# Retention states accumulated undecayed in PSUM, two heads per matmul, decay applied at the output copy

## The chip, the cores and the metric

The kernel runs on one core of a Trainium2 chip. The metric is the device time of one execution in microseconds (us), lower is better. The engines are PE (TensorE), DVE (VectorE), ACT (ScalarE), POOL (GpSimd) and SP (SyncE, here the issuer of nearly all DMAs).

## What is computed

Three stages in fp32, 4 sequences of 768 tokens each, 8 heads of 64:

```python
# 1: attention with a decayed state, per batch b and head h
gamma = 1.0 - 2.0 ** (-5.0 - np.arange(H))
for t in range(S):
    state = gamma * state + outer(k[t], v[t])      # 64 x 64 per head
    y[t] = scale * q[t] @ state
# 2: x (3072, 512) -> h = x @ w_in (512, 2048); g = elu(h); g @ w_out (2048, 512)
# 3: h = x @ w_in (512, 1024); solu = h * softmax(h); layer norm without bias, times g_ln;
#    then @ w_out (1024, 512)
```

## The kernel before, in words

**Attention.** The 768 tokens of a sequence are cut into 6 chunks of C = 128. A step `s` (12 of them, `NS`) treats the same chunk of two sequences, called `one` = 0 and 1 (`step_chunks`, L34). Within a chunk the work is done in parallel: scores `k q` of all 8 heads, masked to the causal half, times `v`; what came before the chunk enters through the 64x64 state of each head, times `q`. The decay is put into the operands: `q` is multiplied by gamma^(t+1) (`decay_q` on POOL, L447), `v` by gamma^-(t+1) (`decay_v` on ACT, L1085, 8 small activations), and the state by gamma^128 per chunk. PE runs, per step:

- `scores` (L546): 16 fp32 matmuls, 64 rows x 128 columns of weights, 128 columns moving, two head rows of the array at a time;
- `key_values` (L564), in all but the last chunk of a sequence: 16 matmuls of 128 rows x 64 columns of weights, 64 columns moving, the heads `hh` and `HH + hh` in the two column halves; each is a sum over one chunk alone, in PSUM bank 6;
- `values` (L578): 16 matmuls of 128 x 64 weights, 128 columns moving, into banks 4 and 5;
- in the same function, in all but the first chunk, state times q (L596): 16 matmuls of 64 x 64 weights, 128 columns moving, one in each quarter of the array.

An fp32 matmul is two passes in the trace, each with its own weight load, so 16 matmuls are 32 instructions there. `skip_group_check` and `start` govern whether a matmul adds to what is in PSUM.

The state goes around through two other engines: DVE's `sum_state` (L807) adds PSUM's bank 6 to the decayed state of before, POOL's `decay_state` (L453) multiplies by gamma^128 into a double buffer, PE waits for `state_done`. DVE also masks the scores (`apply_mask`, L798, two of 128x1024 per step). ACT's `attended` (L1093) copies the step's output out of PSUM in two activations of 128x512. SP loads q, v, k and natural k per step, four DMAs of 512 KB, three steps ahead (`load_step`, L323), each waiting for the end of the step whose buffers it takes.

**The two feed-forward stages.** Each fp32 product there is three fp32r products of high and low parts. Stage 2 runs in 3 blocks (`blk`) of 8 pairs (`i`; `n` counts all 24). A pair is 7 partial products (`up_pair`, L614: Strassen's scheme in Winograd's form), whose sums DVE forms (`keep_u2`, `keep_sum`), with `keep_p1` (L1167) on ACT as the first copy out of PSUM. Stage 3 runs in 12 pairs of 128-token tiles, again with 7 products a pair (`opening_products`, `middle_products`, `last_products`, L675 to L697), then the softmax and norm per tile on DVE (`solu_max`, `solu_product`, `solu_spread`, `solu_variance`, `solu_normalise`, L973 to L1016), `solu_exp` on ACT, `rstd` on POOL, transposes on PE (`norm_transposes`, L737), the split of the transposed tile in `normalised_hi` (ACT, L1241) and `normalised_lo` (DVE, L963), and `solu_down` (L747).

**What sets the order.** Nothing schedules: every engine's order is the order of the calls in its own block, written by hand, and an engine waits at a semaphore with all behind it. The passage from stage 2 to 3 is on DVE L1020 to L1076 with p = 0, on ACT L1272 to L1300 with p = 0, on POOL L528 to L535. The first pair of stage 2 has exceptions for n == 0 (L916, L1199).

## Time and profile before

| | us |
|---|---|
| median of 3 runs (lowest, highest) | 846.46 (846.24, 847.91) |
| the profiled execution | 846.25 |
| its span (first to last instruction) | 844.5 |
| PE busy | 832.6 (99% of the span) |
| DVE busy | 551.6 (65%) |
| ACT busy | 418.6 (50%) |
| POOL busy | 391.9 (46%) |
| moved by DMA | 73.57 MB |

The profiled execution took 846.25 us; 1.75 us of it lie around the span. Attention takes the first 77 us of the span, stage 2 the time to about 580, stage 3 the rest. A matmul's row gives its own duration from issue to the modelled end, so neighbouring rows overlap; the pace of PE is read from the distance of starts. The granted clock of PE is 1.00 (2.4 GHz) in all 40 slices of the page.

### The profile page before, as it was taken

The page shows a single profiled execution, that of the slowest core. Times are in us where ns is not written, and L with a number is a line of the kernel's source. Part 1 is how long each engine was busy: PE and PEld are TensorE (multiplying, and loading weights), DVE is VectorE, ACT ScalarE, POOL GpSimd, SP SyncE. Part 2 cuts the span into 40 slices and gives each one's busy share as a digit, 9 for nine tenths or more (in the row PEclk, how much of TensorE's full clock was granted, in tenths as well). Part 3 has the DMA queues.
Part 4 walks back from the last instruction along what each step waited for, and adds up shares of the span by engine and source line. Part 5 has one row for each costly group of instructions (what it writes and reads, how often), then busy time and mean ns, then how long its engine had stood idle before and what let it go on. Part 6 is the DMA issues. An engine that isn't in the chain of part 4 may idle for free.

```text
span 844.5 us, 12593 instructions
## 1 busy us (share of the span) xinstructions
PE 832.6 (99%) x4853; PEld 690.6 (82%) x4853; DVE 551.6 (65%) x848; ACT 418.6 (50%) x678; POOL 391.9 (46%) x447
## 2 busy tenths in 40 slices
PE   8999999999999999999999999999999999999998
PEld 6898788888888888888888888887878888888886
DVE  3687767767634555575455555888877777777773
ACT  4685666565435555553455554653334433334422
POOL 3687766754025575710367570654353334344200
PEclk9999999999999999999999999999999999999999
DMA  9999400105012010140201003512011111111001
GB/s 352 403 398 339 174 26 27 48 26 178 1 33 67 26 50 26 57 142 1 75 26 51 25 26 99 158 59 85 25 50 50 50 50 49 40 51 50 25 14 50
DMA packets 49499, 73.57 MB, mean 87 GB/s; under 512 B 3232, under 2 KB 23968, under 8 KB 49184
## 3 DMA queue, kind: packets, MB, share of 16 engines
q1 hardware_dynamic: 49008, 72.69, 25.1%
q8 instruction: 39, 0.64, 0.3%
q14 instruction: 20, 0.16, 0.1%
q10 hardware_dynamic: 432, 0.07, 0.1%
HBM read 55.98 MB, written 16.78 MB: 86 GB/s over the span
## 4 chain that ended last, share of the span: by engine, by line
PE 91%; DVE 5%; DMA 1%; ACT 1%; SPq 1%; issue 0%; POOL 0%; DVEq 0%; ACTq 0%
PE ps L656 10%; PE ps L657 10%; PE ps L660 10%; PE ps L609 9%; PE ps L611 9%; PE ps L610 9%; PE ps L757 5%; PE ps L758 5%; PE ps L759 5%; PE ps L668 4%; PE ps L670 4%; PE ps L669 4%; PE ps L586 2%; PE ps L743 2%; PE ps L561 2%; DMA k<-units_dram 1%
## 5 line engine op out<-in xcount | busy, mean ns | idle before, releaser
L479 POOL TENSOR_TENSOR u_lo<-u_raw,u_hi 128x256 fp32r<-128x256 f32 x168 | 141.9, 878 | 192.9 <-ACT u_hi L1113 192.9
L657 PE MATMUL ps<-g_hi,wd_lo 128*128 128x512 f32 x384 | 149.4, 389 | 0.0
L656 PE MATMUL ps<-g_hi,wd_hi 128*128 128x512 f32 x384 | 149.4, 389 | 0.0
L660 PE MATMUL ps<-g_lo,wd_hi 128*128 128x512 f32 x384 | 149.4, 389 | 0.0
L609 PE MATMUL ps<-x_hi,u_hi 128*128 128x512 f32 x336 | 131.3, 391 | 0.8 <-ACT p L1171 0.8
L610 PE MATMUL ps<-x_hi,u_lo 128*128 128x512 f32 x336 | 130.8, 389 | 0.0
L611 PE MATMUL ps<-x_lo,u_hi 128*128 128x512 f32 x336 | 130.7, 389 | 0.0
L474 POOL TENSOR_TENSOR u_raw<-u_raw 128x256 f32<-128x256 f32 x96 | 88.6, 923 | 16.7 <-DMA u_raw<-w_dram 10.8
L660 PEld LDWEIGHTS ps<-g_lo,wd_hi 128*128 128x128 f32 x384 | 72.1, 188 | 15.0
L656 PEld LDWEIGHTS ps<-g_hi,wd_hi 128*128 128x128 f32 x384 | 72.1, 188 | 15.0
L657 PEld LDWEIGHTS ps<-g_hi,wd_lo 128*128 128x128 f32 x384 | 72.1, 188 | 14.9
L518 POOL TENSOR_TENSOR u_lo<-x_raw,u_hi 128x256 fp32r<-128x256 f32 x84 | 66.2, 821 | 22.6 <-ACT u_hi L1228 22.6
L757 PE MATMUL ps<-wd_hi,n_hi 128*128 128x512 f32 x192 | 75.8, 395 | 0.2 <-DVE n_lo L967 0.2
L609 PEld LDWEIGHTS ps<-x_hi,u_hi 128*128 128x128 f32 x336 | 63.1, 188 | 15.3 <-ACT p L1171 1.9
L759 PE MATMUL ps<-wd_hi,n_lo 128*128 128x512 f32 x192 | 74.8, 390 | 0.0
L758 PE MATMUL ps<-wd_lo,n_hi 128*128 128x512 f32 x192 | 74.8, 389 | 0.0
L611 PEld LDWEIGHTS ps<-x_lo,u_hi 128*128 128x128 f32 x336 | 63.1, 188 | 13.1
L610 PEld LDWEIGHTS ps<-x_hi,u_lo 128*128 128x128 f32 x336 | 63.1, 188 | 12.9
L668 PE MATMUL ps<-x_hi,u_hi 128*128 128x512 f32 x168 | 66.9, 398 | 0.0
L524 POOL TENSOR_TENSOR stats<-stats,minus_half 128x1 f32<-128x1 f32 x24 | 13.2, 551 | 115.5 <-DVE stats L1005 115.5
L670 PE MATMUL ps<-x_hi,u_lo 128*128 128x512 f32 x168 | 65.6, 391 | 0.0
L669 PE MATMUL ps<-x_lo,u_hi 128*128 128x512 f32 x168 | 65.4, 389 | 0.0
(87 smaller groups left out, 1486.2 us busy)
## 6 DMA issues: line engine op xcount, KB each, us to landing
u_raw<-w_dram SPq DMA_DIRECT2D x24, 512.0 KB, 3.5
q<-units_dram SPq DMA_DIRECT2D x12, 512.0 KB, 6.5
v<-units_dram SPq DMA_DIRECT2D x12, 512.0 KB, 7.5
k<-units_dram SPq DMA_DIRECT2D x12, 512.0 KB, 8.2
x_between<-x SPq DMA_DIRECT2D x24, 256.0 KB, 2.7
x_raw<-x_between SPq DMA_DIRECT2D x12, 512.0 KB, 3.5
out_dram<-y_sb SPq DMA_DIRECT2D x24, 256.0 KB, 2.0
kn<-units_dram SPq DMA_DIRECT2D x10, 512.0 KB, 8.9
```

The lines of the kernel that those rows point to most:

```text
L479: nc.gpsimd.tensor_tensor(u_lo[n % 2][:, o, :], u_raw[n % 2][:, o, :], u_hi[n % 2][:, o, :].bitcast(f32), ALU.subtract).then_inc(ul_done, 1)
L609: nc.tensor.matmul(bank, hi, x_hi[:, b, k, :], start=(first and k == 0), stop=False, skip_group_check=True)
L610: nc.tensor.matmul(bank, lo, x_hi[:, b, k, :], start=False, stop=False, skip_group_check=True)
L611: done = nc.tensor.matmul(bank, hi, x_lo[:, b, k, :], start=False, stop=(k == 1), skip_group_check=True)
L656: nc.tensor.matmul(ps[:, bank + m, :], hi, g_hi[:, no % 3, :], start=(f == 0), stop=False)
L657: nc.tensor.matmul(ps[:, bank + m, :], lo, g_hi[:, no % 3, :], start=False, stop=False)
L660: last = nc.tensor.matmul(ps[:, bank + m, :], hi, g_lo[:, no % 3, :], start=False, stop=(f == NF1 - 1))
L668: nc.tensor.matmul(bank, x_h, hi, start=(first and k == 0), stop=False, skip_group_check=True)
L670: done = nc.tensor.matmul(bank, x_l, hi, start=False, stop=(k == 1), skip_group_check=True)
L757: nc.tensor.matmul(bank, n_hi[:, par, f, :], hi, start=(f == 0), stop=False)
L758: nc.tensor.matmul(bank, n_hi[:, par, f, :], lo, start=False, stop=False)
L759: last = nc.tensor.matmul(bank, n_lo[:, par, f, :], hi, start=False, stop=(f == NF2 - 1))
```

## The change

1. **States without decay.** `v` is now scaled with the position in the whole sequence, gamma^-(128 c + t + 1), so that states of all chunks can be added as they are. `key_values` accumulates over the chunks in PSUM (`start` only at a sequence's first), in banks 6 and 7. `sum_state` and `decay_state` go. DVE's `copy_state` takes their place: two copies of 64 partitions x 512 out of PSUM, into one of two block-diagonal buffers, which POOL zeroes once. `attended` multiplies by gamma^(128 c), a factor for each partition and head pair, in four activations of 128x256 for two of 128x512.
2. **Two heads to a product.** The weights are now laid out so that heads `hh` and `HH + hh` are neighbours. `key_values` is 8 matmuls of 128x128 weights and 128 columns moving (the off-diagonal 64x64 blocks come out and are not used), state times q is 8 matmuls of 128x128 with the block-diagonal state. `values` keeps its 16 matmuls, now in the order of pairs.
3. **One table DMA** in place of three small ones on ACT.
4. **First pair of stage 2.** For n == 0, ACT's `keep_p1(1)` comes ahead of `split_g_hi`, DVE's `keep_u2(1)` ahead of `split_g_lo`.
5. **Passage from stage 2 to 3.** DVE does product, spread and variance of tile 0 ahead of the copies of stage 2's last block; all of tiles 1 to 3 is written out in a new order; ACT does `solu_exp(1)` ahead of `evacuate` and `split_x2_hi(2)` after; `solu_exp(2)` moves ahead of `normalised_hi(1)`; POOL does `rstd(0)` ahead of `split_x2_lo(2)`.

The weights' and inputs' layouts on the host follow part 2. The order of SP's DMAs is as before. The diff, cut to its core:

```diff
 POOL
+            for part in state:
+                nc.gpsimd.memset(part.rearrange("p n h c -> p (n h c)"), 0.0).then_inc(state_zeroed, 1)
-            def decay_state(s):
-                pool.wait_ge(state_summed, kvs(s + 1))
...
 PE, key_values
-                pe.wait_ge(state_summed, kvs(s))
+                pe.wait_ge(state_copied, 2 * kvs(s))
                 for one in range(2):
                     k, v = kn_sb[slot][:, one, :], v_sb[slot][:, one, :]
                     for hh in range(HH):
-                        for h in (hh, HH + hh):
-                            c = slice(h * D, (h + 1) * D)
-                            last = nc.tensor.matmul(ps_kv[rows(h), one, hh, :], k[:, c], v[:, c], start=True, stop=True,
-                                                    skip_group_check=True)
+                        c = slice(hh * P, (hh + 1) * P)
+                        last = nc.tensor.matmul(ps_state[:, one, hh, :], k[:, c], v[:, c],
+                                                start=(s % NC == 0 and hh == 0), stop=True, skip_group_check=True)
 PE, values
                 if s % NC > 0:
-                    pe.wait_ge(state_done, kvs(s))
+                    pe.wait_ge(state_copied, 2 * kvs(s))
                     for one in range(2):
-                        for pair in range(2):
-                            for half in range(2):
-                                for odd in range(2):
...
+                        for hh in range(HH):
+                            last = nc.tensor.matmul(ps_y_pair(one, hh), state[s % 2][:, one, hh, :],
+                                                    q_sb[slot][:, one, hh * C:hh * C + C],
+                                                    start=False, stop=True, skip_group_check=True)
 DVE
-            def sum_state(s):
...
+            def copy_state(s):
                 dve.wait_ge(kv_done, kvs(s + 1))
+                dve.wait_ge(state_zeroed, 2)
+                if s >= 1:
+                    dve.wait_ge(att_done, s)
+                for r in (slice(0, D), slice(D, P)):
+                    nc.vector.tensor_copy(state[(s + 1) % 2][r, :, :, r], ps_state[r, :, :, r]).then_inc(state_copied, 1)
 ACT, attended
-                    nc.scalar.activation(to, ps_y_all(one), ACT.Copy).then_inc(att_copied, 1)
+                    copied = nc.scalar.activation(to, ps_y_both(hh), ACT.Copy, scale=y_decay[:, at:at + 1])
 ACT, first pair
+                if n == 0:
+                    keep_p1(1)
                 act.wait_ge(g_done, quads(n, G21))
                 split_g_hi(down_no(blk, 0, 2 * i + 1), e21)
-                if n == 0:
-                    keep_p1(1)
 DVE, passage
+            solu_product(0)
+            solu_spread(0)
+            solu_variance(0)
             evacuate(NBLK - 1, 1)
-            solu_product(0)
+            solu_normalise(0)
             dve.wait_ge(p1_copied, 2)
             add(u2[:, :], 1, U2, kept, Y, P6)
-            solu_spread(0)
-            solu_variance(0)
-            solu_normalise(0)
...
```

PE's order in attention, from the first step on (q, k, kn, v, A are SBUF tiles of that name, ps is PSUM; x16 are 16 matmuls, before):

```order
L561 MATMUL ps<-q_81,k_84 128x128 x16
L574 MATMUL ps<-v_90,kn_87 64x64 x16
L586 MATMUL ps<-A_93,v_90 64x128 x16
L561 MATMUL ps<-q_82,k_85 128x128 x16
L574 MATMUL ps<-v_91,kn_88 64x64 x16
L586 MATMUL ps<-A_94,v_91 64x128 x16
L596 MATMUL ps<-q_82,state 64x128 x16
```

The same place in the changed kernel:

```order
L552 MATMUL ps<-q_79,k_82 128x128 x16
L566 MATMUL ps<-v_88,kn_85 128x128 x8
L580 MATMUL ps<-A_91,v_88 64x128 x16
L552 MATMUL ps<-q_80,k_83 128x128 x16
L566 MATMUL ps<-v_89,kn_86 128x128 x8
L580 MATMUL ps<-A_92,v_89 64x128 x16
L587 MATMUL ps<-q_80,state_103 128x128 x8
```

The order of the four kinds is the same; the second and the fourth have half the matmuls, of the full 128x128.

DVE's order at the passage from stage 2 to 3 (L978 is a maximum, L876 the copies of stage 2's last result, L985 the product of tile 0, L946 a sum of stage 3's products, L995 to L1016 spread to normalise), before:

```order
L978 TENSOR_REDUCE stats_55<-h_109 128x1
L980 TENSOR_SCALAR stats_55<-stats_55 128x1
L876 COPY x_1_80<-ps 128x512 x2
L985 TENSOR_TENSOR e_110<-e_110,h_109 128x1024
L946 TENSOR_TENSOR u_77<-p_76,ps 128x512
L991 TENSOR_SCALAR stats_54<-stats_54 128x1
L993 RECIPROCAL stats_54<-stats_54 128x1
L995 BN_STATS bn_56<-e_110 128x6 x2
L1002 TENSOR_TENSOR stats_54<-stats_54 128x1
L1003 BN_AGGR mv_58<-bn_56 128x2
L1005 TENSOR_SCALAR stats_54<-mv_58,stats_54 128x1
L1012 TENSOR_TENSOR stats_54<-stats_54 128x1
```

And in the changed kernel:

```order
L971 TENSOR_REDUCE stats_53<-h_107 128x1
L973 TENSOR_SCALAR stats_53<-stats_53 128x1
L978 TENSOR_TENSOR e_108<-e_108,h_107 128x1024
L984 TENSOR_SCALAR stats_52<-stats_52 128x1
L986 RECIPROCAL stats_52<-stats_52 128x1
L988 BN_STATS bn_54<-e_108 128x6 x2
L995 TENSOR_TENSOR stats_52<-stats_52 128x1
L996 BN_AGGR mv_56<-bn_54 128x2
L998 TENSOR_SCALAR stats_52<-mv_56,stats_52 128x1
L866 COPY x_1_78<-ps 128x512 x2
L1005 TENSOR_TENSOR stats_52<-stats_52 128x1
L1007 TENSOR_SCALAR stats_52<-mv_56,stats_52 128x1
```

The two copies come behind the variance of tile 0, and the sum `u` behind its normalise.

ACT's order in the first pair of stage 2 (L1151 is an exponential, L1160 `split_g_hi`, L1171 `keep_p1`), before:

```order
L1149 ACTIVATE e<-p_76 128x512
L1151 ACTIVATE e<-e 128x512
L1160 ACTIVATE g_hi<-e 128x512
L1171 ACTIVATE p_76<-ps 128x512
L1149 ACTIVATE e<-stash 128x512
```

And in the changed kernel:

```order
L1147 ACTIVATE e<-p_74 128x512
L1149 ACTIVATE e<-e 128x512
L1169 ACTIVATE p_74<-ps 128x512
L1158 ACTIVATE g_hi<-e 128x512
L1147 ACTIVATE e<-stash 128x512
```

The copy of pair 1's first product comes ahead of the split of pair 0's last.

## Rows read from the trace of the kernel before

**Rows 1.** The page: busy time by engine, and the chain that ended last.
```profile
PE 832.6 (99%) x4853; PEld 690.6 (82%) x4853; DVE 551.6 (65%) x848; ACT 418.6 (50%) x678; POOL 391.9 (46%) x447
...
PE 91%; DVE 5%; DMA 1%; ACT 1%; SPq 1%; issue 0%; POOL 0%; DVEq 0%; ACTq 0%
```

**Rows 2.** Busy times in attention: us, PE, PEld, DVE, ACT, POOL, PEclk, DMA share, GB/s.
```profile
19.80:77.07 57.27, 56.20 (x1185) 51.33 (x1185) 42.27 (x38) 41.65 (x105) 45.81 (x31) 1.00 1.06 390
```

**Rows 3.** PE's timeline, attention: start us, us, operation, [idle before <- releaser].
```profile
13.45 2.06 PE L561 MATMUL ps<-q,k 64*128 64x128 f32 x32 [0.32 <-DMA k<-units_dram]
...
19.80 2.06 PE L561 MATMUL ps<-q,k 64*128 64x128 f32 x32 [0.43 <-DMA k<-units_dram]
...
25.65 2.06 PE L561 MATMUL ps<-q,k 64*128 64x128 f32 x32
27.64 1.15 PE L574 MATMUL ps<-v,kn 128*64 128x64 f32 x32
28.62 1.92 PE L586 MATMUL ps<-A,v 128*64 128x128 f32 x32
30.46 1.10 PE L596 MATMUL ps<-q,state 64*64 64x128 f32 x32
31.50 2.06 PE L561 MATMUL ps<-q,k 64*128 64x128 f32 x32
```

**Rows 4.** Waits of the weight loads in 20:77 us: us in total, times, longest.
```profile
PEld ps L561 <- issue: 1.5, 9, 0.2
PEld ps L596 <- issue: 1.5, 9, 0.2
```

**Rows 5.** Instructions by line, 20:76 us: weight loads of attention, busy us, mean ns.
```profile
L561 PEld LDWEIGHTS ps<-q,k 64*128 64x128 f32 x318 | 18.5, 188 | 1.5 <-issue 1.5
```

**Rows 6.** PE's timeline around the first transposes of stage 3.
```profile
584.40 0.39 PE L669 MATMUL ps<-x_lo,u_hi 128*128 128x512 f32 x1
584.63 0.39 PE L670 MATMUL ps<-x_hi,u_lo 128*128 128x512 f32 x1
586.43 1.06 PE L743 MATMUL ps<-ident,e 128*128 128x128 f32 x8 [1.42 <-DVE e L1016]
587.25 0.48 PE L668 MATMUL ps<-x_hi,u_hi 128*128 128x512 f32 x1
```

**Rows 7.** DVE's and ACT's timelines in the step at 26 to 32 us.
```profile
26.86 2.36 DVE L805 TENSOR_TENSOR A<-ps,causal 128x1024 f32<-128x1024 f32 x2 [2.90 <-PE ps L561]
29.13 0.68 DVE L814 TENSOR_TENSOR state_sum<-ps,state 128x512 f32<-128x512 f32 x1
...
31.64 1.09 ACT L1102 ACTIVATE x_raw<-ps 128x512 f32<-128x512 f32 x2 [0.47 <-PE ps L596]
```

**Rows 8.** PE's, then ACT's timeline in the first pair of stage 2.
```profile
92.13 0.39 PE L611 MATMUL ps<-x_lo,u_hi 128*128 128x512 f32 x1
93.35 0.50 PE L609 MATMUL ps<-x_hi,u_hi 128*128 128x512 f32 x1 [0.83 <-ACT p L1171]
...
92.72 0.58 ACT L1171 ACTIVATE p<-ps 128x512 f32<-128x512 f32 x1
```

**Rows 9.** DVE's timeline at the passage, around the first transposes.
```profile
576.18 0.15 DVE L980 TENSOR_SCALAR stats<-stats 128x1 f32<-128x1 f32 x1
578.25 1.29 DVE L876 COPY x<-ps 128x512 f32<-128x512 f32 x2 [1.92 <-PE ps L660]
579.46 1.71 DVE L985 TENSOR_TENSOR e<-e,h 128x1024 f32<-128x1024 f32 x1
...
584.04 0.21 DVE L1005 TENSOR_SCALAR stats<-mv,stats 128x1 f32<-128x1 f32 x1
...
585.36 0.81 DVE L1016 TENSOR_SCALAR e<-e,stats 128x1024 f32<-128x1024 f32 x1
```

**Rows 10.** PE's timeline around the third transposes of stage 3.
```profile
612.37 0.39 PE L670 MATMUL ps<-x_hi,u_lo 128*128 128x512 f32 x1
614.06 1.06 PE L743 MATMUL ps<-ident,e 128*128 128x128 f32 x8 [1.30 <-DVE n_lo L967]
```

More of the change, by code:

```diff
@@ L145, in build @@
                     for s, at in enumerate(y_at)}
-        state = place("state", 2 * 512, f32, P1_AT)[:, :].rearrange("p (s n h c) -> p s n h c", s=2, n=2, h=HH)
-        state_sum = place("state_sum", 512, f32, U2_AT)
+        state = [place(f"state{s}", 2 * HH * P, f32, at)[:, :].rearrange("p (n h c) -> p n h c", n=2, h=HH)
+                 for s, at in enumerate((P1_AT, E_AT))]
         q_decay = place("q_decay", HH * C, f32, U3_AT)
@@ L584, in values @@
                     pe.wait_ge(masked, 2 * s + 1 + one)
-                    for h in range(H):
-                        last = nc.tensor.matmul(ps_y(one, h), v_sb[slot][:, one, h * D:(h + 1) * D], A[s % 2][:, one, h, :],
-                                                start=(one == 0 and h % HH < 2), stop=(s % NC == 0), skip_group_check=True)
+                    for hh in range(HH):
+                        for h in (hh, HH + hh):
+                            c = slice(hh * P + D * (h // HH), hh * P + D * (h // HH) + D)
+                            last = nc.tensor.matmul(ps_y(one, h), v_sb[slot][:, one, c], A[s % 2][:, one, h, :],
+                                                    start=(one == 0 and hh % 2 == 0), stop=(s % NC == 0),
+                                                    skip_group_check=True)
                 if s % NC > 0:
-                    pe.wait_ge(state_done, kvs(s))
+                    pe.wait_ge(state_copied, 2 * kvs(s))
                     for one in range(2):
-                        for pair in range(2):
-                            for half in range(2):
-                                for odd in range(2):
-                                    h = HH * half + 2 * pair + odd
-                                    hh = h % HH
-                                    last = nc.tensor.matmul(ps_y(one, h), state[rows(h), s % 2, one, hh, :],
-                                                            q_sb[slot][rows(h), one, hh * C:hh * C + C],
-                                                            start=False, stop=True, skip_group_check=True)
+                        for hh in range(HH):
+                            last = nc.tensor.matmul(ps_y_pair(one, hh), state[s % 2][:, one, hh, :],
+                                                    q_sb[slot][:, one, hh * C:hh * C + C],
+                                                    start=False, stop=True, skip_group_check=True)
                 last.then_inc(att_done, 1)
@@ L849, in _ @@
                 if s % NC < NC - 1:
-                    sum_state(s)
+                    copy_state(s)
                 for i in {4: (0,), 5: (1, 2), 6: (3,)}.get(s, ()):
@@ L1088, in decay_v @@
                 for h in range(H):
-                    c = slice(h * D, (h + 1) * D)
-                    last = nc.scalar.activation(v[:, :, c], v[:, :, c], ACT.Copy, scale=v_decay[:, h:h + 1])
+                    c, at = slice(h * D, (h + 1) * D), s % NC * H + h
+                    last = nc.scalar.activation(v[:, :, c], v[:, :, c], ACT.Copy, scale=v_decay[:, at:at + 1])
                 last.then_inc(v_decayed, 1)
@@ L1095, in attended @@
                 act.wait_ge(att_done, s + 1)
-                for one, n in enumerate(step_chunks(s)):
-                    blk, half, at = place_of(n)
-                    if blk == 0:
-                        to = x_raw[:, 2 * half:2 * half + 2, :, at * C:(at + 1) * C]
-                    else:
-                        to = y_out_sb[s][:, one, :].rearrange("p (b k t) -> p b k t", b=2, k=2)
-                    nc.scalar.activation(to, ps_y_all(one), ACT.Copy).then_inc(att_copied, 1)
+                for hh in range(HH):
+                    if s < CB:
+                        to = x_raw[:, hh // 2:hh // 2 + 3:2, hh % 2, s * C:(s + 1) * C]
+                    else:
+                        to = y_out_sb[s][:, :, hh * C:(hh + 1) * C]
+                    at = s % NC * HH + hh
+                    copied = nc.scalar.activation(to, ps_y_both(hh), ACT.Copy, scale=y_decay[:, at:at + 1])
+                    if hh % 2 == 1:
+                        copied.then_inc(att_copied, 1)
             def wd_split_hi(f):
```

133 lines of the change are left out of this document (63 added, 70 removed).

## The prediction, on record before the changed kernel ran

> **What bounds the kernel now.** I read the page first: PE is busy 99% of the span and makes up 91% of the chain that ended last, DVE 5% [rows 1]. So what counts is PE's own time, and the few gaps in it. Then attention by itself, because the DMA rows there are also full: between 19.80 and 77.07 us PE is busy 56.20 of 57.27 us, while the DMA share is 1.06 [rows 2]. Two resources stand close together; which one sets the pace is told by who waits. PE's timeline has waits for the k load only before the second and third step, 0.32 and 0.43 us, and from 25.65 on the groups follow each other without one [rows 3]. PE is the bound there, DMA just under it. DVE, ACT and POOL are busy 42.27, 41.65 and 45.81 of the 57.27 us [rows 2] and wait for PE or for loads.
>
> The step at 25.65 us, read by the distance of starts [rows 3]: scores 1.99 us (25.65 to 27.64), `key_values` 0.98, `values` 1.84, state times q 1.04, together 5.85. Each group is 32 passes. The scores' passes run two side by side (upper and lower rows), those of the state four side by side.
>
> **The change, part by part.**
>
> *Two heads to a product (PE).* `key_values` and state times q go from 16 matmuls to 8, 16 passes each, but a pass now takes the whole array and nothing runs beside it. What does such a pass take? The trace of before has no fp32 product of 128x128 with 128 columns. Three rows bound it. The scores stream the same 128 columns and load the same 128 columns of weights, 188 ns a load [rows 5], and 16 pairs take 1.99 us; 0.2 of that is the change of array shape before them, where the weight loads pause with nothing to wait for [rows 4]: (1.99 - 0.2) / 16 = 0.112 us. The transposes have 128x128 in fp32 and 128 columns: 8 in 0.82 us, 0.103 each (586.43 to 587.25) [rows 6], the lower bound. The upper: an fp32r product of 512 columns comes every 0.23 us (584.40 to 584.63) [rows 6], against 0.213 for 512 columns at the granted 2.4 GHz, so a full weight load may cost 0.017 us that isn't hidden; 128 columns of fp32 at two cycles each are 0.107, together 0.124. I take 0.112, from the nearest row in data type, columns and load.
>
> A group is then 16 x 0.112 = 1.79 us, and each is followed by a change of shape, as both neighbours have another one. `key_values` had none behind it before, since `values` has its shape (128x64). I take 0.15 us for a change, between none (lower bound) and the 0.2 of [rows 4]. So 1.94 us a group: `key_values` +0.96, state times q +0.90. Each is in 10 of the 12 steps: 10 x 1.86 = **+18.6 us**. With 0.103 and no change it is 10 x (2 x 1.65 - 2.02) = +12.8, with 0.124 and 0.2 it is 10 x (2 x 2.18 - 2.02) = +23.4. The halved number of instructions gives nothing, as columns and weight columns set the pace.
>
> *What of it is slack.* The waits for k before the second and third step (0.32 + 0.43 [rows 3]) shrink when PE comes later: **-0.75**. After that there is nothing to hide it under.
>
> *The state's way round.* `sum_state` (0.68 us on DVE [rows 7]) becomes two copies of 512 elements each, some 1.36 us as an estimate from the same row; POOL's decay goes. PE never waited for the state, so what goes is worth 0. What comes must stay hidden: `copy_state` waits for `key_values`, ends some 1.5 us later, and is needed by state times q only after `values` (1.84 us), and by the next `key_values` after the next scores. DVE has room: 42.27 us busy in 57.27 before [rows 2], some 49 in 74 now. 0, with up to +0.2 a step if the copy is late.
>
> *`attended`.* Two activations of 128x512, 1.09 together [rows 7], become four of 128x256; half the elements and the same overhead, an estimate of 1.6 in all. ACT gains 6 us of work in a stretch that grows by 18 and in which it had 15 idle [rows 2]: 0. The next `values`, which waits for it, comes some 3.9 us after the end of a step. The memsets of the state on POOL (2 x 128x1024) lie in the wait for the first q, the one table DMA in the wait for v: 0.
>
> *First pair.* PE's starts stand 1.22 us apart at 92.13, by ACT's `keep_p1(1)` at 92.72, which was queued behind `split_g_hi` [rows 8]. What it copies is the first product of its pair, two products ahead of the gap; moved ahead, the copy is done before PE arrives. 1.22 less the usual 0.23: **-1.0** (bounds -1.0 and 0).
>
> *Passage.* PE has two holes: before the first transposes 584.63 to 586.43, 1.80 - 0.23 = 1.57 us, waiting for `normalise` of tile 0 [rows 6]; before the third 612.37 to 614.06, 1.69 - 0.23 = 1.46 us, waiting for `normalised_lo`, which DVE had queued behind tile 3's normalise [rows 10]. In the new order DVE uses its idle time from 576.3 to 578.25 for tile 0; product to variance took 579.46 to 584.25 with a sum among them of 0.6 [rows 9], so 4.2 us: done at 580.5. Copies (1.2) and normalise (1.2) end by 583, before PE's 584.9: the first hole goes. In the second, tiles 2 and 3 are finished while PE is in `solu_down`: it goes too. But `normalised_lo(1)` now stands behind product and spread of tile 2, and `solu_down(1)` waits for it: an estimate by the same durations has it some 0.6 us late. Together -1.57 - 1.46 + 0.6 = **-2.4**, bounds -3.0 and 0.
>
> *Sum*: 846.25 (the profiled execution; 0.21 under the median) + 18.6 - 0.75 - 1.0 - 2.4 = **860.7 us**.
>
> **A rule that is weighed.** The transposes run one pass per 0.103 us [rows 6]. The Trainium skill, TensorE: Matmul & The Clock Gate, section Back-to-back issue gap, has about 81 ns per matmul in a stream with N=128, loads included. By that, the groups would be 16 x 0.081 + 0.15 = 1.45 us, and the sum 846.25 + 8.7 - 0.75 - 3.4 = 850.8. No pass of 128 columns over the full array comes that close to the next in these rows, so it gets 4%.
>
> **The rivals.**
>
> *A full pass takes 0.053 us* (one column a cycle at 2.4 GHz), and what looks like two side by side is one behind the other. For: the fp32r products do run 512 columns in 0.23 [rows 6]. Against: the transposes' 0.103, and the state's passes come 32 to 1.04 us, 0.033 each, below 0.053, so that some do run side by side [rows 3]. Then a group is 16 x 0.053 + 0.15 = 1.0 us, as now, and only the mended gaps count: 846.25 - 0.1 - 3.4 = 842.7, faster. It decides from the point where a pass takes under 0.067 us (10 x (32 x 0.067 + 0.3 - 2.02) = 4.15 = all gains). 5%.
>
> *Attention is bound by its loads.* The DMA share of 1.06 [rows 2] speaks for it; then PE's added time would fall into waits. Against: no wait in [rows 3] after 20 us. 842.9, faster. 3%.
>
> *The weight loads are not hidden in a full array.* Then each pass is 0.188 [rows 5] + 0.107 = 0.30 us, a group 4.9, and the time 846.25 + 77.8 - 4.2 = 920. Against: the transposes and the fp32r products load 128x128 and come 0.103 and 0.23 apart [rows 6]. 2%. The Trainium skill, same page, section The mechanism, speaks for this one: a weight load overlaps a running matmul only when its row group differs, which in a full array it never does. By that rule these two rows could not be as they are.
>
> **How the numbers follow.** The forecast has 86%. Its ends: 846.25 + 12.8 - 0.75 - 1.0 - 3.0 = 854.3, and 846.25 + 23.4 - 0.75 = 868.9 with no gain from either reorder. Both ends need all terms at their bounds, so 855 to 867 holds some 82% in all, leaving out the small cases on both sides. Under 0.2% (1.7 us) a measurement of this kernel tells nothing. Slower by more: the forecast less 1%, plus 4% and 2%: 91%. Faster: 5% and 3%. Within 0.2%: 1%.
>
> **What would show it.** In the profile of the changed kernel: matmuls of `key_values` and of state times q at a distance of about 0.11 us, 16 passes each; a step of 7.7 us in place of 5.85; PE's busy time up by 16 to 18 us; attention's end near 94 us; the DMA share there down to about 0.8; no wait for ACT p in the first pair; at most one short wait of PE around the passage, for `n_lo`. Wrong if the step stays near 6 us (passes of 0.05 us, or loads as the bound), if PE waits for DVE's state copy in each step, or if the holes of the passage stand elsewhere in stage 3.

## The result, and the profile after

| us | before | after |
|---|---|---|
| median (lowest to highest) | 846.38 (846.24 to 847.91, 4 runs) | 864.02 (862.94 to 864.49, 4 runs) |
| ratio, with its 95% interval | | 1.0192 (1.0174 to 1.0211) |
| the profiled execution | 846.25 | 864.49 |
| its span | 844.5 | 862.7 |

The change makes the kernel slower by 1.9%, 17.6 us between the medians. The forecast was 860.7, with 855 to 867 as its range. The profiled execution, 864.49 us, lies 3.8 us above it; where these went is told further down.

The busy times on the page of the changed kernel answer to [rows 1]; PE makes up 92% of its chain that ended last:

```profile
PE 853.2 (99%) x4533; PEld 711.1 (82%) x4533; DVE 561.9 (65%) x858; ACT 423.8 (49%) x702; POOL 380.3 (44%) x439
```

PE has 320 instructions fewer and is busy 20.6 us longer. The span grew by 18.2 us, so all that was lost is PE's own time, and some idle time went away besides. The forecast had named 16 to 18 us more for PE, attention's end near 94 us and a DMA share near 0.8; the profile has 20.6, 97.5 and 0.88. Attention by itself (PE, PEld, DVE, ACT, POOL, granted clock, DMA share, GB/s), against [rows 2]:

```profile
19.85:97.64 77.79, 76.74 (x962) 71.14 (x962) 53.01 (x49) 44.76 (x120) 37.22 (x24) 1.00 0.88 295
```

PE is as full as before (76.74 of 77.79 us), while the DMA share fell from 1.06 to 0.88: the same bytes in a longer time. The rest of attention follows from PE's timeline, which answers to [rows 3]:

```profile
8.36 3.64 PE L552 MATMUL ps<-q,k 64*128 64x128 f32 x32 [2.19 <-DMA k<-units_dram]
11.93 2.06 PE L566 MATMUL ps<-v,kn 128*128 128x128 f32 x16
...
23.66 2.06 PE L552 MATMUL ps<-q,k 64*128 64x128 f32 x32
25.64 2.05 PE L566 MATMUL ps<-v,kn 128*128 128x128 f32 x16
27.63 1.97 PE L580 MATMUL ps<-A,v 128*64 128x128 f32 x32
29.52 2.05 PE L587 MATMUL ps<-q,state 128*128 128x128 f32 x16
31.51 2.06 PE L552 MATMUL ps<-q,k 64*128 64x128 f32 x32
...
95.71 2.05 PE L587 MATMUL ps<-q,state 128*128 128x128 f32 x16
97.52 0.47 PE L600 MATMUL ps<-x_hi,u_hi 128*128 128x512 f32 x1
```

By the distance of starts a step is now 1.98 for the scores, 1.99 for `key_values` (0.98 before), 1.89 for `values` (1.84) and 1.99 for state times q (1.04): 7.85 us in place of 5.85. No group of this step carries a wait, so no other engine has a part in the two microseconds that it gained. The first group of scores is another matter: it took 3.57 us (8.36 to 11.93) where all the later ones take 1.98.

The granted clock around that first group, 6 to 12 us, of the changed kernel, in the columns of the row above:

```profile
6.00:12.00 6.00, 3.81 (x34) 3.42 (x33) 1.78 (x2) 2.44 (x8) 1.03 (x1) 0.72 1.03 387
```

And of the kernel before, the same stretch:

```profile
6.00:12.00 6.00, 4.50 (x83) 3.77 (x83) 3.50 (x5) 2.45 (x8) 1.03 (x1) 1.00 1.05 400
```

The mean granted clock was 0.72 in one and 1.00 in the other: in the profiled execution of the changed kernel part of these 6 us ran at 1.2 GHz, after PE had stood idle for 2.19 us before k came. That is 3.57 - 1.98 = 1.6 us. The second run of the same kernel, below, shows that they come and go without the change.

Waits of PE in the changed kernel (us in total, times, longest; left out are the start's and two for `A` of 0.5 each, which the kernel before has too, and one of 0.3 for `e` near the end):

```profile
PE ps L552 <- DMA k<-units_dram: 2.2, 1, 2.2
...
PE ps L600 <- ACT p L1169: 0.8, 1, 0.8
PE ps L748 <- DVE n_lo L960: 0.7, 2, 0.5
```

The waits for k before the second and third step are gone (one is left, for the first). In the passage, PE's timeline where the first transposes and then the first `solu_down` behind the sums stand, for [rows 6] and [rows 10]:

```profile
605.08 0.39 PE L661 MATMUL ps<-x_hi,u_lo 128*128 128x512 f32 x1
605.30 1.03 PE L734 MATMUL ps<-ident,e 128*128 128x128 f32 x8
...
617.93 0.39 PE L661 MATMUL ps<-x_hi,u_lo 128*128 128x512 f32 x1
618.77 0.50 PE L748 MATMUL ps<-wd_hi,n_hi 128*128 128x512 f32 x1 [0.46 <-DVE n_lo L960]
```

The first transposes follow at the usual 0.22 us, and the hole of 1.69 before the third ones is gone too. In their place stands one hole of 0.84 for `n_lo`, 0.62 over the usual distance.

One wait is not where the forecast had everything settled: `L600 <- ACT p`. It isn't the one of [rows 8], since pair 1's is gone. It stands one pair later, before pair 2 of stage 2 (the third):

```profile
127.50 0.39 PE L602 MATMUL ps<-x_lo,u_hi 128*128 128x512 f32 x1
128.70 0.50 PE L600 MATMUL ps<-x_hi,u_hi 128*128 128x512 f32 x1 [0.81 <-ACT p L1169]
```

1.20 us between starts, 0.97 over the usual 0.23. The kernel before has no such hole. What ACT did ahead of that copy:

```profile
118.84 1.71 ACT L1111 ACTIVATE u_hi<-u_raw 128x1792 fp32r<-128x1792 f32 x1 [1.85 <-POOL u_raw L468]
...
128.07 0.58 ACT L1169 ACTIVATE p<-ps 128x512 f32<-128x512 f32 x1
```

ACT stood 1.85 us at the split of the weights' sums, with everything behind it, among it `keep_p1(2)` at 128.07. POOL, which makes those sums, had itself waited 2.10 us for the load `u_raw`:

```profile
115.29 3.52 POOL L468 TENSOR_TENSOR u_raw<-u_raw 128x256 f32<-128x256 f32 x4 [2.10 <-DMA u_raw<-w_dram]
```

And SP had issued that load behind 14 others:

```profile
100.43 7.65 SPq L356 DMA_DIRECT2D wd_raw<-w_dram  x14
108.13 0.49 SPq L352 DMA_DIRECT2D u_raw<-w_dram  x1
```

Stage 2 starts at 97.52 here and at 77.07 before, so the load was issued 10.6 us into stage 2, against 9.6 before (86.63):

```profile
79.48 7.10 SPq L354 DMA_DIRECT2D wd_raw<-w_dram  x14
86.63 0.43 SPq L350 DMA_DIRECT2D u_raw<-w_dram  x1
```

The first theory was therefore: the loss is the two heads to a product alone, 2.0 us a step, and part 4's gain has moved into a new hole whose cause is the late load. The rivals: the undecayed scheme itself costs something (a state or an output that comes late); the pass is slow by its streamed columns and not by its weights; the new hole comes from ACT's longer `attended`, or would have been there without part 4.

### The profile page after: what moved, and what is told of

The parts are those of the page before. It is cut to its first block, busy times and chain, and to the rows that moved or that the text cites. A ratio compares the mean times of both kernels' runs of the same rounds, so it can differ in the third digit from the quotient of the medians.

```text
span 862.7 us, 11968 instructions
## 1 busy us (share of the span) xinstructions
PE 853.2 (99%) x4533; PEld 711.1 (82%) x4533; DVE 561.9 (65%) x858; ACT 423.8 (49%) x702; POOL 380.3 (44%) x439
## 4 chain that ended last, share of the span: by engine, by line
PE 92%; DVE 3%; DMA 2%; ACT 1%; SPq 1%; issue 1%; POOL 0%; DVEq 0%; ACTq 0%; POOLq 0%
PE ps L647 10%; PE ps L651 10%; PE ps L648 10%; PE ps L600 8%; PE ps L602 8%; PE ps L601 8%; PE ps L748 4%; PE ps L749 4%; PE ps L750 4%; PE ps L659 4%; PE ps L661 4%; PE ps L660 4%; PE ps L552 3%; PE ps L580 3%; PE ps L587 2%; PE ps L566 2%
## 5 line engine op out<-in xcount | busy, mean ns | idle before, releaser
L600 PE MATMUL ps<-x_hi,u_hi 128*128 128x512 f32 x336 | 131.3, 391 | 0.8 <-ACT p L1169 0.8
L600 PEld LDWEIGHTS ps<-x_hi,u_hi 128*128 128x128 f32 x336 | 63.1, 188 | 15.1 <-ACT p L1169 1.9
```

The costliest lines, as they stand in the source:

```text
L600: nc.tensor.matmul(bank, hi, x_hi[:, b, k, :], start=(first and k == 0), stop=False, skip_group_check=True)
```

## The experiments

All were timed beside the kernel before, which had a median of 847.79, 847.85 and 847.48 us in the three batches (the first comparison had 846.38). The batches ran on three different chips, so times are compared by their ratios to the kernel before, and small differences by the traces. "The hole" is always the distance of two starts on PE less the usual 0.23.

### Part 4 undone

```diff
 ACT
-                if n == 0:
-                    keep_p1(1)
                 act.wait_ge(g_done, quads(n, G21))
                 split_g_hi(down_no(blk, 0, 2 * i + 1), e21)
+                if n == 0:
+                    keep_p1(1)
```

and the same for `keep_u2(1)` and `split_g_lo` on DVE, with the wait in `keep_u2` that went with it.

> The changed kernel with the first pair of stage 2 in the order of before (keep_p1(1) behind split_g_hi, keep_u2(1) behind split_g_lo). Theory A, the gap is only moved: PE waits about 1.0 us for ACT p at the second pair again, the gap at the third pair (1.20 us between starts in the changed kernel) goes, and the time is that of the changed kernel within 0.3 us. Theory B, the reorder is worth its 1.0 us and the gap at the third pair has another cause: both gaps are there, and the time is 1.0 us above the changed kernel.

866.08 us (863.71 to 866.9), ratio 1.0213 (1.0196 to 1.023), not set apart from the changed kernel by its interval. The trace tells more, PE's timeline:

```profile
112.98 0.39 PE L602 MATMUL ps<-x_lo,u_hi 128*128 128x512 f32 x1
114.25 0.50 PE L600 MATMUL ps<-x_hi,u_hi 128*128 128x512 f32 x1 [0.88 <-ACT p L1166]
...
129.16 0.39 PE L602 MATMUL ps<-x_lo,u_hi 128*128 128x512 f32 x1
130.98 0.50 PE L600 MATMUL ps<-x_hi,u_hi 128*128 128x512 f32 x1 [1.44 <-ACT p L1166]
```

Both holes are there: 1.04 in the second pair, as before, and 1.59 in the third, larger than with part 4. So neither expectation holds as written. What is shown is that the hole in the third pair doesn't come from part 4. What part 4 is worth here is not: by holes it would be 2.63 - 0.97 = 1.7 us, but in this execution the load `u_raw` was late by itself.

```profile
117.11 4.00 POOL L468 TENSOR_TENSOR u_raw<-u_raw 128x256 f32<-128x256 f32 x4 [3.47 <-DMA u_raw<-w_dram]
```

SP issued it 10.6 us into stage 2 (108.58 less 97.98), as in the changed kernel, yet POOL could start on it only at 19.1 us in place of 17.8 (115.29 less 97.52), and took 0.5 longer. That accounts for most or all of the 1.59, so an estimate of part 4's worth from these rows is at most some 0.3 us.

### Part 5 undone

The order of DVE, ACT and POOL at the passage as before, among it:

```diff
 DVE
+            evacuate(NBLK - 1, 1)
             solu_product(0)
+            dve.wait_ge(p1_copied, 2)
+            add(u2[:, :], 1, U2, kept, Y, P6)
             solu_spread(0)
             solu_variance(0)
-            evacuate(NBLK - 1, 1)
             solu_normalise(0)
...
```

> The changed kernel with the passage from stage 2 to 3 as before on DVE, ACT and POOL. If the new passage gives what the prediction counts, the two holes of about 1.8 and 1.7 us between PE's starts return before the first and third transposes, the hole of 0.85 us goes, and the time is 2.4 us above the changed kernel. If PE's later arrival (attention is longer) has changed the passage, it is less.

867.12 us (866.83 to 868.63), ratio 1.0233 (1.022 to 1.0247). Its waits of PE:

```profile
PE ps L734 <- DVE e L1009: 1.7, 2, 1.4
PE ps L734 <- DVE n_lo L960: 1.3, 1, 1.3
```

The holes of [rows 6, 10] are back (1.80 and 1.68 between starts), the one before `solu_down(1)` is gone. By the holes that is 1.57 + 1.45 - 0.62 = 2.4 us; by the medians 2.65 over the changed kernel's second run below (864.47, 1.0183 to 1.0219, just apart from this one's interval). The two ran on different chips, and all four executions here had the lower mean clock of 0.998, against two of four there, so the holes are the better measure. Part 5 is worth what was forecast.

### Attention of before, parts 4 and 5 kept

The kernel before, with the new orders of parts 4 and 5 alone:

```diff
 ACT
+                if n == 0:
+                    keep_p1(1)
                 act.wait_ge(g_done, quads(n, G21))
                 split_g_hi(down_no(blk, 0, 2 * i + 1), e21)
-                if n == 0:
-                    keep_p1(1)
 POOL
+            rstd(0)
             split_x2_lo(2)
-            rstd(0)
```

> The kernel before with the new order of the first pair and of the passage alone. If all of the loss is in attention, this is faster than before by 2.4 us (passage) plus 0 (first pair, if the gap moves on to the third pair) or plus 1.0 (if the gap goes): 844.0 or 843.0 us. The attention step stays at 5.85 us.

845.12 us (843.7 to 847.65, 12 runs), ratio 0.9969 (0.9957 to 0.998): faster than before by little, but clear of noise. A step takes 5.85 us again. The third pair has a hole of 0.50 here too, so part 4 alone turns the 1.0 of the second pair into half a microsecond saved. With part 5's 2.4 that is 2.9, against 2.7 between the medians.

### States undecayed, but one head to a product

Part 1 without part 2: PSUM sums without decay, factor at the output, and the halves and quarters of the array that the kernel before used. Parts 3, 4 and 5 stay.

```diff
 PE, key_values and state times q
-                        c = slice(hh * P, (hh + 1) * P)
-                        last = nc.tensor.matmul(ps_state[:, one, hh, :], k[:, c], v[:, c],
+                        for h in (hh, HH + hh):
+                            c = slice(hh * P + D * (h // HH), hh * P + D * (h // HH) + D)
+                            last = nc.tensor.matmul(ps_state[rows(h), one, hh, rows(h)], k[:, c], v[:, c],
...
+                                    last = nc.tensor.matmul(ps_y(one, h), state[s % 2][rows(h), one, hh, rows(h)],
```

> The changed kernel with the states still summed in PSUM without decay and the decay at the output copy, but each head a matmul of its own, in the quarters and halves of the array that before used (16 matmuls each for key_values and state times q). Theory A, the full-array passes are the loss: the step returns to 5.85 us, and the time to before's less the passage's 2.4 us, 844 us. Theory B, the undecayed scheme costs too (two DVE copies, four ACT activations, accumulation in PSUM): the step stays above 5.85 us, and the time above 846.4 us.

847.0 us (844.01 to 851.11, 12 runs), ratio 0.9995 (0.9981 to 1.001). PE's timeline of one step:

```profile
25.93 2.06 PE L550 MATMUL ps<-q,k 64*128 64x128 f32 x32
27.92 1.15 PE L564 MATMUL ps<-v,kn 128*64 128x64 f32 x32
28.90 1.92 PE L577 MATMUL ps<-A,v 128*64 128x128 f32 x32
30.75 1.10 PE L587 MATMUL ps<-q,state 64*64 64x128 f32 x32
```

Every group has the distance of [rows 3], to 0.01 us: 5.85 a step. The whole 2.0 us a step belong to part 2. The median lies 1.9 us over the run before it, whose step is the same, and the intervals are just apart. Its three runs at a mean clock of 1.000 took 844.01, 844.26 and 845.56, the nine others (0.995 to 0.998) 846.03 and more. But ten of the twelve runs before it were under 1.000 too, and took from 843.9 us on, so the clock alone doesn't explain the 1.9. The traces have one difference: the hole in the third pair is 0.75 here and 0.50 there. The rest stays open; the last two runs below ask again.

### The changed kernel again

> The changed kernel itself, on the chip and beside the runs of before that the next three have. Step of attention 7.85 us as in its first profile; one hole between PE's starts of about 1.2 us at the third pair of stage 2 and of 0.85 us in the passage; 17 to 18 us above before.

864.47 us (863.02 to 866.74), ratio 1.0201 (1.0183 to 1.0219). The profiled execution took 863.02. Here the clock was 1.00 from 6 to 12 us, and the first scores took their 2.0 us. Set beside the 864.49 of the first profile this shows the 1.6 us at the start to be the execution's and not the kernel's. The step is 7.85, the third pair's hole 0.95.

### The load of `u_raw(2)` ahead of six of the fourteen

```diff
 SP
             for f in range(2, NF1):
                 load_wd(f)
+                if f == 9:
+                    load_u(2)
...
-                    if NFP * blk + i + 2 < NU:
+                    if 2 < NFP * blk + i + 2 < NU:
                         load_u(NFP * blk + i + 2)
```

> The changed kernel with one DMA moved on SP: the load of the third pair's weights (u_raw of n = 2) goes out after 8 of the 14 loads of w_out instead of after all. Theory A, the hole at the third pair comes from that load, which lands late behind w_out (115.29 us, when POOL's sums start; ACT's split waits 1.85 us for them, and keep_p1 with all of ACT behind it): the hole goes or shrinks under 0.3 us, and the time is 0.9 us below the changed kernel. Theory B, the hole is the length of DVE's and ACT's own chain (H21, exponent, activate): it stays at 1.2 us and the time is the same.

862.18 us (861.71 to 863.44), ratio 1.0174 (1.016 to 1.0187): 2.3 us under the run above by the medians, with intervals that just overlap. The profiled execution took 862.09, 0.93 less than the one above, as against a hole of 0.95; the clock at the start was 1.00 in both. SP's, POOL's and ACT's timelines:

```profile
104.82 0.33 SPq L352 DMA_DIRECT2D u_raw<-w_dram  x1
...
111.98 4.36 POOL L470 TENSOR_TENSOR u_raw<-u_raw 128x256 f32<-128x256 f32 x4
...
116.37 1.71 ACT L1113 ACTIVATE u_hi<-u_raw 128x1792 fp32r<-128x1792 f32 x1 [0.56 <-POOL u_raw L470]
```

POOL takes the sums without a wait, ACT waits 0.56 for 1.85, and PE has no wait for `ACT p` any more. The late load is the cause of the hole, and the rival of a longer chain on ACT and DVE is out.

### `attended` in two copies

Two activations of 128x512 as before the change. This kernel leaves out the factor of the second head pair of each bank and uses that of the first for both.

```diff
-                for hh in range(HH):
+                for b in range(2):
...
-                    copied = nc.scalar.activation(to, ps_y_both(hh), ACT.Copy, scale=y_decay[:, at:at + 1])
+                    at = s % NC * HH + 2 * b
+                    nc.scalar.activation(to, ps[:, 4 + b, :].rearrange("p (n k t) -> p n k t", n=2, k=2), ACT.Copy,
+                                         scale=y_decay[:, at:at + 1]).then_inc(att_copied, 1)
```

> The changed kernel with attended in two activations of 128x512 again (the factor of the second head pair of each bank is left out, that of the first used for both). The prediction costed the four at nothing. If that holds, attention's step stays at 7.85 us and the time is that of the changed kernel. Rival, it costs behind attention: SP's last store and with it the loads of w_out and of the third pair start 0.5 us earlier here, and the hole at the third pair shrinks by as much (1.2 to 0.7).

864.34 us (862.63 to 867.97), ratio 1.0208 (1.0189 to 1.0228), no difference in the medians. In attention nothing moved: 7.85 a step. Behind it, SP began with the weights for `w_out` 2.61 us into stage 2 (98.58 against 95.97) in place of 2.92 (99.15 against 96.23). So 0.3 us of SP's lateness comes from the four smaller copies of the last step, whose stores SP issues first. Whether the hole shrinks with it is not shown: it is 0.68 here, but without this edit it is anything from 0.68 to 0.97 (0.97 and 0.95 in the two profiles of the changed kernel, 0.68 with part 5 undone, 0.73 and 0.70 in the next run and in the one with 16 warming matmuls). The forecast costed `attended` at 0. That holds for attention, and behind it for PE as far as these runs can tell.

### `key_values` with half the columns streamed

128x128 weights as in the change, 64 columns of v moving in place of 128. This kernel leaves out the states of the upper heads and uses those of the lower for both; DVE's copies read the same 64 columns twice.

```diff
-                        last = nc.tensor.matmul(ps_state[:, one, hh, :], k[:, c], v[:, c],
+                        last = nc.tensor.matmul(ps_state[:, one, hh, 0:D], k[:, c], v[:, hh * P:hh * P + D],
```

> The changed kernel whose key_values stream 64 columns instead of 128 against the same 128x128 weights (the states of the upper heads are left out, those of the lower used for both). What sets the 0.112 us of a pass? If the streamed columns do (two cycles each): passes of about 0.06 us, key_values 1.1 instead of 1.98 us, 9 us less in all, 855. If the weight load of 128 columns does: passes stay at 0.11, the time within 0.5 us of the changed kernel.

865.56 us (862.53 to 867.04), ratio 1.0206 (1.0186 to 1.0227). PE's timeline, first the group, then the same group in two short windows, each of which shows the passes in it from its first one on:

```profile
24.29 2.00 PE L566 MATMUL ps<-v,kn 128*128 128x64 f32 x16
26.22 1.97 PE L580 MATMUL ps<-A,v 128*64 128x128 f32 x32
...
24.56 0.50 PE L566 MATMUL ps<-v,kn 128*128 128x64 f32 x3
24.67 0.50 PE L566 MATMUL ps<-v,kn 128*128 128x64 f32 x3
```

And the weight loads of that group, then those of `values` in the changed kernel (busy us, mean ns, idle before):

```profile
L566 PEld LDWEIGHTS ps<-v,kn 128*128 128x128 f32 x128 | 14.9, 191 | 1.0
L580 PEld LDWEIGHTS ps<-A,v 128*64 128x64 f32 x348 | 18.8, 137 | 2.7 <-issue 1.4 <-DVE A L796 0.4
```

Half the streamed columns make the group 1.93 in place of 1.99 us, where a pass paced by its columns alone would have made it some 1.1. The passes still come 0.11 us apart, and the load is the same as in the changed kernel, whose row is this one to the digit. So with 128 columns of weights a pass takes 0.112 us, whether 64 or 128 columns stream. That doesn't make the load the only pace: `values` has 64 columns of weights, a load of 137 ns in place of 191, and 128 columns moving, and its passes, two side by side, still take 1.84 us for 16 pairs [rows 3], 0.11 each. Only where both are 64, in `key_values` of before, does a pair take 0.06 (0.98 us for 16). The forecast's row, the scores, has 128 of both and could not tell them apart. The Trainium skill, TensorE: Matmul & The Clock Gate, section LDWEIGHTS, has the load's time go with its columns, columns over 1.2 in ns; an estimate from that is 107 ns for 128 and 53 for 64. The difference of the two rows here, 54 ns, agrees, and 0.112 between passes is near the 107; the loads' own durations, 191 and 137, are longer.

### One head to a product, but in two quarters

The change's layout, with tiles of 64 rows and 64 columns for state times q where head `hh` takes the upper rows and left columns and head `HH + hh` the lower rows and right columns; two of the array's quarters stay unused. `key_values` has 64 columns of weights again, one matmul per head.

```diff
 PE, state times q
...
-                            last = nc.tensor.matmul(ps_y_pair(one, hh), state[s % 2][:, one, hh, :],
-                                                    q_sb[slot][:, one, hh * C:hh * C + C],
...
+                                    last = nc.tensor.matmul(ps_y(one, h), state[s % 2][rows(h), one, hh, rows(h)],
+                                                            q_sb[slot][rows(h), one, hh * C:hh * C + C],
...
```

> The changed kernel with a matmul for each head again, but its new places kept: key_values in 16 matmuls of 128x64 (left and right half of the array in turn), state times q in 16 of 64x64, whose rows and columns both follow the same half, so only two of the four quarters of the array are used. If tiles run side by side only where they are different parts of the array: key_values back to 0.98 us, state times q stays at 1.9 (16 pairs of 0.11), step 6.9 us, 9 us below the changed kernel: 855. If a 64x64 matmul is cheap wherever it lies: step 5.85 us and 845.

854.61 us (853.66 to 858.24), ratio 1.0092 (1.0074 to 1.0109). PE's timeline:

```profile
21.50 1.96 PE L591 MATMUL ps<-q,state 64*64 64x128 f32 x32
23.40 2.06 PE L552 MATMUL ps<-q,k 64*128 64x128 f32 x32
25.38 1.15 PE L566 MATMUL ps<-v,kn 128*64 128x64 f32 x32
26.36 1.92 PE L580 MATMUL ps<-A,v 128*64 128x128 f32 x32
```

`key_values` is back at 0.98 us: its weights are 64 columns wide, and two such passes go side by side. State times q takes 1.90, hardly less than the 1.99 of the full array, while the same tiles spread over all four quarters take 1.04 [rows 3]. Its gain came from four passes at a time, not from small tiles.

### Three more matmuls ahead of the first load

`WARM` is the number of bf16 matmuls on zeros that PE runs before the first k is there.

```diff
-WARM = 13
+WARM = 16
```

> The changed kernel with 16 warming matmuls instead of 13 ahead of the first scores. In its first profile PE stood idle from about 6.3 to 8.4 us and the first scores took 3.64 us in place of 2.06, at a granted clock of 0.72 in 6 to 12 us. Theory, the idle time let the clock fall, in some executions: with 16 the first scores always take 2.06 us, the profile's clock is 1.00, and the median falls by up to 1.6 us with less scatter between runs. Rival, the fall is not from the idle time: nothing changes, or PE starts later by the added matmuls.

862.91 us (862.45 to 865.1), ratio 1.0187 (1.0172 to 1.0203). PE's wait for the first k fell to 1.25 us, and the first scores took their usual time (8.85 to 10.84).

The median is 1.6 us under that of the changed kernel's second run, but they come from two chips and their intervals overlap, and 13 often kept the clock too. Of the eleven profiles with `WARM` = 13 (the two of before and after the change, and nine of the runs here) six had a granted clock of 1.00 in the first scores and five less. In the five PE had waited 2.06, 2.19, 2.39, 2.77 and 3.25 us for k; in the six 1.50, 1.62, 1.71, 1.79, 1.85 and, out of line, 2.74. The three profiles with 16 all kept it, at waits of 1.25, 2.10 and 1.18 us. So the loss goes with a long wait in most cases, and with 13 the kernel before is exposed to it as well. The worth of 16 is likely but not shown; it does no harm.

### Both attentions, with everything that helped

Parts 4 and 5, the earlier load and `WARM` = 16, once with the attention of before:

> Attention as in the kernel before, with the new order of the first pair and of the passage, the third pair's load earlier, and 16 warming matmuls. Step 5.85 us, no hole over 0.5 us from stage 2's start to the passage: 0.9 us below the version without the earlier load (845.1 on another chip), and up to 1 us for the clock: 843 to 844 us, 0.4% below before. It is not, if the holes move on again.

and once with the undecayed states in four quarters:

> The same, but with the undecayed states summed in PSUM, a head to a matmul in the old quarters. It frees POOL of 16 us and costs DVE and ACT 7 and 5, none of which PE waits for: the time of the version with before's attention within 0.3 us. If the scheme had a gain or loss of its own, this pair shows it.

843.56 us (843.01 to 845.32), ratio 0.9956 (0.9943 to 0.9969), and 843.6 us (843.48 to 844.73), ratio 0.9959 (0.9947 to 0.9971). Both beat the kernel before and the changed one, and they are alike to 0.04 us. So the undecayed scheme (with part 3, which was never tried alone) costs nothing and brings nothing where the third pair's load is early and the clock is kept. Neither profile has a wait of PE in stage 2. What made the 1.9 us between the two attentions in the first batch is not shown; 0.25 of it was the hole in the third pair, which the earlier load removes.

## Why the prediction was right, and where it wasn't

**The bound.** PE's own time, not loads: right. The rival in which attention waits for its loads (842.9) is out by the DMA share of 0.88 and the lack of waits after 20 us.

**The pass.** 0.112 us was taken from the scores, with 0.103 and 0.124 as ends. The changed kernel shows it directly. Three short windows in the group of `key_values` at 25.64, each listing the passes in it from its first one on, and one at the end of attention:

```profile
26.98 0.50 PE L566 MATMUL ps<-v,kn 128*128 128x128 f32 x3
27.09 0.50 PE L566 MATMUL ps<-v,kn 128*128 128x128 f32 x3
27.20 0.50 PE L566 MATMUL ps<-v,kn 128*128 128x128 f32 x3
...
97.16 0.61 PE L587 MATMUL ps<-q,state 128*128 128x128 f32 x4
```

The starts are 0.11 apart. The pass was right. A group takes 1.98 to 1.99 us, 16 x 0.112 is 1.79, so a change of shape costs 0.19 to 0.20, as the forecast had read from the scores, and the 0.15 that it then took was too little, within its bounds. One half of it lies at the end of the group: the last pass starts at 27.42 (27.20 and two more), `values` at 27.63, 0.21 later. The other lies at its start: 26.98 is the twelfth pass, 1.34 us after the first, where eleven distances make 1.23. The last group of attention takes only 1.81 us (95.71 to 97.52) because stage 2 behind it uses the full array too: of the four passes from 97.16 the last starts at 97.49, 0.03 before stage 2. The Trainium skill, TensorEngine Tiling (Array Packing), section Key Properties, says that a change of mode drains the engine. The 0.2 us here agree with it, though no run takes the drain by itself. What was missed in the steps: `key_values` +1.0 where +0.96 was forecast, state times q +0.95 where +0.90, and `values` 0.05 us longer, which had been left alone; ten of each make +1.4. Against that stand the last group's missing change of shape (0.2) and 0.15 more slack than forecast (below). As a check on the sum, from the end of the first scores to stage 2 the changed kernel takes 97.52 - 11.93 = 85.59 us. The one before takes 66.84 (77.07 less 10.23, the end of its first scores at 8.24 + 1.99). The difference, 18.75, stands against 18.6 - 0.75 = 17.85 in the forecast: 0.9 short.

**The rival passes.** 0.053 us a pass (842.7) fell with the first group of `key_values`, and so did 0.30 (920). The 0.081 that gave 850.8 is not seen in the fp32 passes over the full array; even with 64 streamed columns they come 0.11 apart. The Trainium skill, TensorE: Matmul & The Clock Gate, section The mechanism, has the rule that this takes another row group; every such pass contradicts it, and the measurement decides. The same section of the Trainium skill names a second way, a background weight buffer; the trace is in keeping with it, but can't show the buffer.

**Slack.** -0.75 for the waits for k in the second and third step: both are gone, as forecast. By the distance of starts they were worth 0.9: `values` before the second scores took 2.24 us (11.21 to 13.45) in place of 1.84, state times q before the third 1.54 (18.26 to 19.80) in place of 1.04.

**The state's way round.** 0 was right, and by the margin that the forecast had worked out. DVE's row in the step at 24 to 32 us, against [rows 7]:

```profile
27.73 1.41 DVE L805 COPY state<-ps 64x512 f32<-64x512 f32 x2 [0.51 <-PE ps L566]
```

The copies end at 29.14 (an estimate had them at 1.36 us, they take 1.41), and state times q starts at 29.52. 0.4 us of cover is left; a shorter `values` would uncover them.

**`attended`.** 1.57 us for four activations at 1.6 forecast, and hidden in attention. What the forecast did not follow is the last step: behind it SP's stores and then the loads for stage 2 wait for these copies, by 0.3 us.

**First pair.** This term of the sum failed: "1.22 less the usual 0.23: -1.0". The hole of [rows 8] did go, but PE came to the third pair earlier by as much and met a hole of 0.97 there. So the net gain was 0.0 in place of 1.0. The forecast had looked one pair ahead for part 4 and took stage 2's loads as untouched, since SP's order is as before. The load of the third pair is one that PE outruns as soon as it no longer stops in the second: with the attention of before, part 4 brings 0.5 of the 1.0 (a hole of 0.50 stays). With the new one the hole is 0.68 to 0.97. The load is issued later against PE (10.6 us into stage 2 in the first profile and 10.2 in the second, against 9.6), of which 0.5 is a later start of SP's loads for `w_out`, 0.3 of that by the copies; how late it then lands also differs from one execution to the next.

**Passage.** -2.4 forecast, 1.57 + 1.46 - 0.62 = 2.41 found, and 2.4 to 2.7 by undoing it. Tile 0's normalise lies ahead of PE's transposes with 3 us to spare:

```profile
601.55 0.81 DVE L1009 TENSOR_SCALAR e<-e,stats 128x1024 f32<-128x1024 f32 x1
```

**The sum.** 860.7 forecast, 864.49 in the profile: +1.6 by the clock in the first scores, +0.1 for a later first k, +0.9 in the steps, +1.0 for the first pair, 0 for the passage: 3.6 of 3.8 us. The first two are the execution's own and would not be in the forecast of another; in the second profile of the same kernel (863.02) the clock held and k came at 8.66, so that its 2.3 us over the forecast are 0.4 + 0.9 + 1.0. That the forecast lay low is no accident of the clock alone: 1.9 us of it are its own, the price of a change of shape and the first pair.

## What to carry to other kernels

Before two small products are made into one large one, ask what runs beside the small ones: halving the number of instructions cost time here, since two products of 64 columns of weights, or four of one quarter each, already ran together, and half of the large product is zeros or thrown away. A mended hole counts for what is left after the next one, so follow the waiting engine's later work (here ACT, POOL, SP back to a load) until the time it has gained is really kept. And the parts of such a change are worth separate runs: two heads to a product cost 20 us, the new order at the passage gave 2.4, and the states without decay were worth nothing either way.

## What the runs showed of the hardware

- Full-array fp32 passes with 128 columns of weights come one per 0.112 us, while each load lasts 0.191 by its own row; with 64 streamed columns in place of 128 the distance stays, and the group of 16 goes from 1.99 to 1.93 us only. With 64 columns of weights and 128 streamed, 16 pairs side by side take 1.84 us; with 64 of both 0.98.
- 32 fp32 passes of 64x64 weights and 128 columns take 1.04 us when spread over all four quarters of the array, and 1.90 in two quarters.
- A change of the array's shape costs a full-array group about 0.2 us (1.98 to 1.99 for 16 passes of 0.112), half of it behind its first pass and half behind its last. `values`, with a change at both sides, takes 1.89, and 1.84 with one.
- The granted clock can fall to 1.2 GHz in the first scores, after an idle stretch behind the warm-up matmuls: with 2.19 us of it they took 3.57 us in place of 1.98. Of eleven profiles with 13 warm-up matmuls five lost the clock there, at waits of 2.06 us and more, and six kept it, five of them at 1.85 and less and one at 2.74. The mean clock of a whole run then shows it only in the third decimal (0.998).
